# Gated linear attention ahead of a mixture of experts on one core: k scaled on GpSimd, the last two chunks interleaved

## The edit

- `kt` = k times `after` moves from DVE to GpSimd. There it waits for the chunk's `b` scan and for the scores of the chunk before. The loads of q and k wait for `kt` too.
- GpSimd makes all routing constants (some 40 small operations) behind the last chunk instead of between the first eight; the first additions into `w_lo`, which GpSimd issues, come behind them.
- The first loads of slots 1 and 2 take 48 of 64 rows in each half; GpSimd zeroes the rows ahead of them.
- For the last chunk, q is scaled before the chunk ahead of it is masked, the scores go ahead of the part inside that chunk, and own tiles and PSUM banks (`at_last`, `yT_last`, `pa_last`, `yl_last`) hold its results. ACT copies the logits of both chunks ahead of their rows of y.
- PE no longer makes the five filling matmuls at each batch's first and last chunk (`FILL_EDGE`); eight stand behind the attention (`WARM_TAIL`). ACT makes f two chunks ahead before it copies y.

```diff
@@ sync, first loads
                     load_z(0, 0, DP)
                     load_qk(0, 0, DP)
-                    load_z(1, 1, DP)
                     load_v(0, 0)
-                    load_qk(1, 1, DP)
-                    load_z(2, 2, DP)
+                    sp.wait_ge(rows_zeroed, 1)
+                    load_z(1, 1, D)
+                    load_qk(1, 1, D)
+                    load_z(2, 2, D)
...
                     sp.wait_ge(qt_done, n - SLOTS + 1)
+                    sp.wait_ge(kt_done, n - SLOTS + 1)
                     load_qk(n, s, D)
@@ gpsimd
+            nc.gpsimd.memset(zqk[:, 1:SLOTS], 0.0).then_inc(rows_zeroed, 1)
             nc.gpsimd.memset(back[:], 0.0).then_inc(pads_set, 1)
...
                 nc.gpsimd.tensor_copy(total[:, n % NC], after[:, :, 0]).then_inc(total_kept, 1)
-                if n == 0:
-                    levels()
-                if n == 1:
-                    coarse_starts()
-                    coarse_steps()
-                if n > 1:
-                    pool.wait_ge(b_done, n + 1)
...
+                pool.wait_ge(b_done, n + 1)
+                s = n % NC % SLOTS
+                pool.wait_ge(qk_loaded[s], n // NC * (32 * NC // SLOTS) + 32 * (n % NC // SLOTS + 1))
+                if n > 0:
+                    pool.wait_ge(a_done, 2 * n)
+                nc.gpsimd.tensor_tensor(kt[:, n % 2, :, :], zqk[:, s, 2], after[:, :, 1:C + 1], ALU.mult).then_inc(kt_done, 1)
...
+            levels()
+            coarse_starts()
+            coarse_steps()
+            coarse_groups()
+            next_starts()
+            next_steps()
+            next_groups()
+            next_bits()
+            next_ends()
@@ scalar
-                    if older:
-                        y_over(bi if c > 0 else bi - 1, (c - 1) % NC, n - 1)
+                    if older and not (last and c == NC - 1):
                         if splitting:
                             act.wait_ge(w_first_hi, n - PIECE_LAG + 1)
                         if ahead:
                             decay(bi + (c + 2) // NC, (c + 2) % NC)
+                        y_over(bi if c > 0 else bi - 1, (c - 1) % NC, n - 1)
...
                 if last:
                     yT_over(n, True)
-                    y_over(bi, NC - 1, n)
+                    act.wait_ge(y_turned, n)
+                    logits_kept(n - 1, yl)
+                    act.wait_ge(y_turned, n + 1)
+                    logits_kept(n, yl_last)
+                    y_rows(bi, NC - 2, n - 1, yl)
+                    y_rows(bi, NC - 1, n, yl_last)
@@ vector
-                nc.vector.tensor_tensor(kt[:, c % 2, :, :], zqk[:, c % SLOTS, 2], after[:, :, 1:C + 1], ALU.mult).then_inc(kt_done, 1)
                 nc.vector.tensor_tensor(qt[:, c % 2, :, :], zqk[:, c % SLOTS, 1], b[:, :, 1:C + 1], ALU.mult).then_inc(qt_done, 1)
...
+                    masked = at_last if last and c == NC - 1 else at
+                    scores = pa_last if last and c == NC - 1 else pa
+                    if last and c == NC - 2:
+                        dve.wait_ge(a_done, 2 * n + 2)
+                        scaled(bi, c + 1)
@@ tensor
-                if not final and c in (0, NC - 1):
-                    for i in range(FILL_EDGE):
-                        nc.tensor.matmul(pt[:, 0:P], ident[:], ident[:], start=True, stop=True)
...
+                    if final:
+                        scores(pa_last)
...
+                    else:
+                        pe.wait_ge(v_loaded[(NC - 1) % SLOTS], B * (16 * NC // SLOTS))
+                        inside(n, NC - 1, True)
+                        pe.wait_ge(sdec_done, B * (NC - 1))
+                        earlier(n, NC - 1, None, True)
                         pe.wait_ge(least_set, 1)
                         nc.tensor.transpose(pl, least[:, 0:1], ident[:]).then_inc(least_turned, 1)
...
             batches(pe, body)
+            for i in range(WARM_TAIL):
+                nc.tensor.matmul(ps[:, 1, 0:P], ident[:], ident[:], start=True, stop=True)
```

More of the change, by code:

```diff
@@ L41, in build @@
     PER_STEP = 5
-    FILL_EDGE = 5
     STORE_LAG = 5
@@ L47, in build @@
     OH_PART = 6
+    WARM_TAIL = 8
     WARM_WAIT = 7
@@ L238, in build @@
         pt = ps[:, 4, :]
-        py_last = ps[:, 3:5, 0:2 * C]
         pa = [ps[:, 5 + i, :] for i in range(2)]
+        pa_last = [ps[:, 0, :], ps[:, 4, :]]
+        py_last = ps[:, 5:7, 0:2 * C]
         pl = ps[0:1, 0, 0:P]
@@ L246, in build @@
         yl = px[:, 0:NP * (2 * D + E)].rearrange("p (j n) -> p j n", n=2 * D + E)
+        yl_last = ps[:, 3, 0:NP * (2 * D + E)].rearrange("p (j n) -> p j n", n=2 * D + E)
         vt = [ps[:, 0:3, :].rearrange("p a n -> p (a n)"), ps[:, 3:6, :].rearrange("p a n -> p (a n)")]
@@ L268, in build @@
         pads_set = sem("pads_set")
+        rows_zeroed = sem("rows_zeroed")
         wg_loaded = sem("wg_loaded")
@@ L339, in build @@
         levels_made = sem("levels_made")
+        coarse_set = sem("coarse_set")
         levels_set = sem("levels_set")
@@ L391, in build @@
         l_parts = nc.alloc_sbuf_tensor_at("l_parts", [P, NT, NP, E], F32, offset=w_hi_at + 4 * COL_OUT)
+        at_last = nc.alloc_sbuf_tensor_at("at_last", [P, 2, NP, C], F32, offset=w_hi_at + 4 * COL_OUT + 8192)
+        yT_last = nc.alloc_sbuf_tensor_at("yT_last", [P, 2, NP // 2, C], F32, offset=w_hi_at + 4 * COL_OUT + 4096)
         def half(j, a):
@@ L573, in body @@
                     load_v(1, 1)
-                    load_qk(2, 2, DP)
+                    load_qk(2, 2, D)
                     load_v(2, 2)
@@ L668, in next_ends @@
                 made(nc.gpsimd.tensor_scalar(theta[:, 1:2], is_lev[:, 0:1], NOT_FULL, None, ALU.mult))
-                nc.gpsimd.memset(floor_at[:, 0:1], -FLOOR).then_inc(levels_set, 1)
                 nc.gpsimd.memset(floor_at[:, 2:3], FLOOR).then_inc(levels_set, 1)
@@ L692, in coarse_groups @@
                     made(nc.gpsimd.tensor_scalar(last_step[:, kind, :], starts, width[-1], None, ALU.mult))
+                nc.gpsimd.memset(floor_at[:, 0:1], -FLOOR).then_inc(coarse_set, 1)
             def levels():
@@ L808, in yT_over, with y_rows @@
                 act.wait_ge(y_done, n + 1)
-                nc.scalar.copy(yT[:].rearrange("p a i t -> p a (i t)"), py_last if final else py).then_inc(yT_copied, 1)
+                nc.scalar.copy((yT_last if final else yT)[:].rearrange("p a i t -> p a (i t)"), py_last if final else py).then_inc(yT_copied, 1)
             def y_over(bi, c, n):
                 act.wait_ge(y_turned, n + 1)
+                y_rows(bi, c, n, yl)
+                logits_kept(n, yl)
+            def y_rows(bi, c, n, yl):
                 if not isinstance(n, int) or n >= SLOTS:
@@ L816, in y_over, with logits_kept @@
                 nc.scalar.copy(y[:, c % SLOTS, :].rearrange("p (j n) -> p j n", j=NP), yl[:, :, 0:2 * D]).then_inc(y_copied, 1)
+            def logits_kept(n, yl):
                 nc.scalar.copy(l_parts[:, bass.ds(n, 1)].rearrange("p o j e -> p (o j) e"), yl[:, :, 2 * D:2 * D + E]).then_inc(l_kept, 1)
@@ L872, in body @@
                         decay(0, 2)
-                    if splitting:
+                    if splitting and not (last and c == NC - 1):
                         negate_piece(n - PIECE_LAG)
@@ L876, in body @@
                     yT_over(n, True)
-                    y_over(bi, NC - 1, n)
+                    act.wait_ge(y_turned, n)
[4 more added lines that the diff above has]
+                    y_rows(bi, NC - 1, n, yl_last)
+                    act.wait_ge(w_first_hi, n - PIECE_LAG + 1)
+                    negate_piece(n - PIECE_LAG)
                     for c in range(NC - PIECE_LAG, NC):
@@ L901, in body @@
                     if kind == 2:
-                        act.wait_ge(levels_set, 3)
+                        act.wait_ge(levels_set, 2)
                         start_next(theta_spread[2], 1, 1)
@@ L1074, in body @@
                         nc.vector.tensor_reduce(least[:, 0:1], lowest[:], AX.XY, ALU.min).then_inc(least_set, 1)
+                    masked = at_last if last and c == NC - 1 else at
[3 more added lines that the diff above has]
+                        scaled(bi, c + 1)
                     for a in range(2):
                         dve.wait_ge(a_done, 2 * n + a + 1)
-                        nc.vector.tensor_tensor(at[:, a, :, :], pa[a].rearrange("p (h t) -> p h t", t=C),
+                        nc.vector.tensor_tensor(masked[:, a, :, :], scores[a].rearrange("p (h t) -> p h t", t=C),
                                                 causal[:, None, :].to_broadcast([P, NP, C]), ALU.mult).then_inc(at_done, 1)
-                    if more:
+                    if more and not (last and c == NC - 2):
                         scaled(bi + (c + 1) // NC, (c + 1) % NC)
@@ L1089, in _ @@
             ok = dve.value_load(sound[0:1, 0:1], min_val=0, max_val=1)
-            sum_logits(slice(0, NT - 1), NT - 1)
-            sum_logits(slice(NT - 1, NT), NT)
```

(50 more changed lines are left out.)

## The program it belongs to

```python
# attn: B, H, S, D = 4, 8, 768, 48
f = 1 / (1 + exp(-f_logit))
for t in range(S):
    state = f[:, :, t, :, None] * state + einsum('bhd,bhe->bhde', k[:, :, t], v[:, :, t])
    y[:, :, t] = einsum('bhd,bhde->bhe', q[:, :, t], state)

# moe: x = y as (3072, 384); logits = x @ w_gate; the largest logits first, each token to one expert,
# 384 tokens an expert; h = relu(x[mask] @ w1[e]); out[mask] = h @ w2[e]     (F = 1024)
# moe2: h = x @ w_in; out = (h * cos(h)) @ w_out                              (F = 2048)
```

## The kernel as it stood

| what | value |
|---|---|
| time, median of 3 | 838.42 us (837.05 to 838.58) |
| the profiled execution's own time | 843.49 us, its span 841.8 us |
| granted PE clock, mean | 0.972 |
| busy over the span | PE 95%, DVE 57%, ACT 55%, POOL 14% |
| busy from 80 to 100 us | PE 19.54, DVE 19.76, ACT 16.57, POOL 4.72 us of 20 |
| DMA from 80 to 100 us | share 0.92, 249 GB/s |
| scores of chunk 1 and of chunk 23 start at | 19.06 and 128.83 us |
| DMA from 150 to 170 us, from 175 to 195 us | share 0.99 to 1.06; 0 |
| GpSimd copy of 128x4, of 128x192 in the attention | 0.19, 0.34 us |

### One profiled run, no edit

How to read it: one execution, slowest core, us unless ns; L and a number is a source line. 1 busy time by engine, 2 the same in 40 slices (tenths; PEclk the granted TensorE clock), 3 DMA queues, 4 the chain that set the end, 5 groups by cost and what they waited for, 6 DMA issues and landing times.

```text
span 841.8 us, 15676 instructions
## 1 busy us (share of the span) xinstructions
PE 795.9 (95%) x5684; PEld 770.6 (92%) x5684; DVE 483.2 (57%) x974; ACT 467.1 (55%) x889; POOL 117.1 (14%) x200
## 2 busy tenths in 40 slices
PE   4999997786899999999999999999999999999995
PEld 4888886776899999999999999999999999999994
DVE  7999996767226625551763466156426725561662
ACT  3777774546438725941773386268428734942542
POOL 6521222000300020102012000201110120001001
PEclk9999998967899999999999999999999999999998
DMA  9898987910660714343272416144331814250000
GB/s 203 238 260 255 242 233 163 284 33 1 140 201 18 148 57 151 74 77 110 95 140 62 153 21 128 56 149 89 79 126 61 149 56 149 51 98 29 1 1 28
DMA packets 27801, 97.10 MB, mean 115 GB/s; under 512 B 4400, under 2 KB 10544, under 8 KB 25840
## 3 DMA queue, kind: packets, MB, share of 16 engines
q0 software_dynamic: 8480, 40.90, 23.0%
q1 hardware_dynamic: 19280, 55.66, 21.8%
HBM read 87.11 MB, written 9.44 MB: 115 GB/s over the span
## 4 chain that ended last, share of the span: by engine, by line
PE 76%; DVE 5%; issue 1%; ACT 1%; POOL 0%; DMA 0%; DVEq 0%; ACTq 0%; POOLq 0%
PE ps L1494 24%; PE ps L1496 24%; PE ps L1495 24%; PE ps L1417 3%; PE ps L1489 1%; DVE junk L1176 1%; DVE junk L1155 1%; DVE ohl L1250 0%; ACT junk L920 0%; DMA xg<-x_rows,idx 0%; DVE nth L1117 0%; PE ps L1313 0%; DVE Vx L1127 0%; POOL xg L765 0%; DVE at L1077 0%
## 5 line engine op out<-in xcount | busy, mean ns | idle before, releaser
L1494 PE MATMUL ps<-m_hi,w_hi 128*128 128x384 f32 x384 | 130.8, 341 | 0.2 <-DVE m_lo L1275 0.2
L1496 PE MATMUL ps<-w_hi,h_lo 128*128 128x384 f32 x384 | 129.7, 338 | 0.0
L1495 PE MATMUL ps<-w_lo,h_hi 128*128 128x384 f32 x384 | 129.3, 337 | 0.0
L1495 PE MATMUL ps<-m_lo,w_hi 128*128 128x384 f32 x384 | 129.1, 336 | 0.0
L1496 PE MATMUL ps<-m_hi,w_lo 128*128 128x384 f32 x384 | 129.0, 336 | 0.0
L1494 PE MATMUL ps<-w_hi,h_hi 128*128 128x384 f32 x384 | 128.9, 336 | 0.0
L1262 DVE SCALAR_TENSOR_TENSOR h_lo<-ps,h_hi 128x384 fp32r<-128x384 f32 x64 | 35.7, 558 | 152.0 <-ACT h_hi L946 152.0
L946 ACT ACTIVATE h_hi<-ps 128x384 fp32r<-128x384 f32 x64 | 31.5, 492 | 145.6 <-PE ps L1496 145.6
L1282 DVE TENSOR_TENSOR h_lo<-turn,h_hi 128x384 fp32r<-128x384 f32 x128 | 71.0, 555 | 57.6 <-ACT h_hi L969 57.6
L979 ACT ACTIVATE turn<-ps,quarter 128x384 f32<-128x384 f32 x128 | 73.8, 577 | 46.1 <-PE ps L1496 46.0
L973 ACT ACTIVATE turn<-turn 128x384 f32<-128x384 f32 x128 | 67.6, 528 | 42.6 <-DVE turn L1292 42.6
(11 more groups left out here) (241 smaller groups left out, 1539.4 us busy)
## 6 DMA issues: line engine op xcount, KB each, us to landing
w_lo<-in_w_dram POOLq DMA_DIRECT2D x16, 1536.0 KB, 11.0
w_raw<-in_w_dram SPq DMA_DIRECT2D x14, 1536.0 KB, 7.3
zqk<-in_zqk_dram SPq DMA_DIRECT2D x42, 192.0 KB, 3.7
w_raw<-in_wfirst_dram SPq DMA_DIRECT2D x24, 256.0 KB, 4.6
w_lo<-in_wfirst_dram POOLq DMA_DIRECT2D x2, 3072.0 KB, 25.9
vin<-in_vrow_dram SPq DMA_DIRECT2D x24, 192.0 KB, 4.2
x_rows<-y SPq DMA_DIRECT2D x24, 192.0 KB, 4.0
zqk<-in_zqk_dram SPq DMA_DIRECT2D x42, 96.0 KB, 3.8
```

The source lines that it names most:

```text
L1494: nc.tensor.matmul(out, w[0], x[0], start=first, stop=False)
L1495: nc.tensor.matmul(out, w[0], x[1], start=False, stop=False)
L1496: return nc.tensor.matmul(out, w[1], x[0], start=False, stop=last)
```

## Measured

Faster: a run takes 0.81% less time than it did.

| | before | after |
|---|---|---|
| time, median of 13 each, same chip | 837.87 us (836.49 to 842.47) | 830.81 us (828.05 to 836.08) |
| ratio, 95% interval | | 0.9919 [0.9901, 0.9937] |
| profiled execution: its time, its span | 843.49, 841.8 us | 832.48, 830.7 us |
| mean granted PE clock of it | 0.972 | 0.980 |
| b scan of chunk 1 starts | 11.33 us | 11.58 us |

The kernel is 7.06 us (0.8%) faster by the medians. The two profiled executions are 11.1 us apart, since the one of before is longer than all 13 that were timed (843.49 against a median of 837.87); so the traces are used here for where time goes, and the medians for how much.

A forecast was written before the change was run, and what follows sets the result against it. VectorE was taken to bound the kernel up to about 130 us, with TensorE close behind. Chunks 6.6, end 2.5 and start 0.7 us sum to 9.8, taken as 9: 829.5 us, range 824 to 836.

The forecast's parts named there:

- VectorE binds, then TensorE, at 4.69 us a chunk: Attention chunks: without kt VectorE could do about 4.3 us, but TensorE then binds at 4.69 instead of 4.99 us.
- 0.30 us a chunk: Attention, 22 chunks from 19.06 to 128.83 us: 4.69 instead of 4.99 us each, 6.6 us in all.
- The fillers as 0.22 us a chunk: Filling matmuls at batch edges on TensorE: 1.35 us a batch, so removing them was counted as 0.22 us a chunk.
- k on GpSimd takes about 1.3 us beside the masking, and delays no scan: Each chunk: GpSimd's kt, about 1.3 us, runs beside VectorE's masking (1.26 us) and then qt; need not delay the next scan.
- DMA should just do: Attention loads: DMA, at a share of 0.92, carries the same bytes in 4% to 6% less time and just manages.
- The tail, 2.5 us: Last b scan's end to largest logit: reordering the last two chunks takes about 9.7 instead of 12.2 us, 2.5 less.
- The start, 0.7 us: Start of the kernel: the fillers that go gain perhaps 0.7 us.
- "No cost" for the constants and the later additions: Behind attention: constants (about 12 us) and later w_lo additions fall into the routing, DMA idle from about 172 us; no cost.
- GpSimd's kt over 2.5 us by shared reads, the way to the other side: Attention: kt shares reads with VectorE, scans wait, 24 chunks of 5.2 us end at about 842 us; chance of slower 0.11.

## Afterwards

### Why the prediction was right, and where it missed

The prediction was 829.5 us, in a range of 824 to 836; 830.81 us was measured against 837.87 before, 7.06 us faster. The main cause is that the scaling of k left VectorE, in a kernel whose fillers on TensorE had gone too. From chunk 3 to chunk 22 the time fell from 95.56 to 89.31 us, 5.03 to 4.70 us a chunk. With k put back on VectorE alone it was 95.40 us, and the kernel took 838.88 us, as long as before. With the fillers alone put back it was 93.03 us, and the kernel took 838.75 us. By an estimate from the traces, about 2.7 us of the gain up to the largest logit (9.72 us) were lost again behind attention. That the gain up to the largest logit came out as the sum of the forecast had it (9.8 us) is in part luck, as the start brought 1.0 us more than forecast and the end of the attention 1.2 us less. What the forecast lacks is the loss behind attention: it took 9 us for the whole, and 7.06 were measured.

- **VectorE binds, then TensorE, at 4.69 us a chunk: the number right, the second half of the reason not.** TensorE takes 4.67 us from scores to scores in the mean after the change. But VectorE still waits for nothing from 38 to 112 us (19.62 of 20 us busy from 80 to 100), while TensorE waits for the masking five times, 3.0 us in all, where it waited 0.7 us before. VectorE does a chunk in 4.43 us, not 4.3, and in 5.8 us at two batch ends, where a small operation of its own took 1.2 us beside GpSimd: 4.67 in the mean. Both engines are close to their limit, and that the mean falls on TensorE's forecast is luck. TensorE binds once the fillers are put back: VectorE then waits 3.3 us for it in the same stretch.
- **0.30 us a chunk: about right, 0.33.** It is 6.25 us in the 19 chunks from 3 to 22, where the forecast makes 5.7 of them.
- **The fillers as 0.22 us a chunk of the time before: wrong in its reason.** The prediction had read 4.87 us a chunk from one pair of scores and explained the mean of 4.99 by the fillers. Those two figures leave 0.12 us a chunk, not 0.22, and the b scans stand 5.0 us apart in nearly every chunk of the kernel before, with fillers or not, and 5.02 us with k on VectorE and no fillers at all: TensorE's fillers filled time that VectorE left it, as long as VectorE was the limit. Without them chunks 3 to 22 took 0.16 us less with k on VectorE, and 3.7 us less with k on GpSimd. The move of k was worth 2.5 us with fillers and 6.1 us without. So the sum held, and its two terms can't be told apart: each part is worth most when the other is there.
- **k on GpSimd takes about 1.3 us beside the masking, and delays no scan: right in most chunks,** with 1.18 us. What it missed is the small operations: `lowest`, of 24 columns, took 1.2 us instead of 0.15 where it met GpSimd's kt, at two of the four batches' ends.
- **DMA should just do: it did.** Its share rose from 0.92 to 1.07 from 80 to 100 us, and from 38 to 112 us VectorE waited for no load.
- **The tail, 2.5 us: mis-sized, 1.3 us.** In the last chunk q is scaled right behind the b scan, at the same time as k on GpSimd, and took 1.68 us instead of 0.68. The rest of the difference isn't explained.
- **The start, 0.7 us: mis-sized.** It brought 1.7 us net up to chunk 3 (1.94 less 0.25). With the fillers put back, the way from chunk 1 to 3 was 1.6 us longer; in the kernel before TensorE took 2.50 us for the first set. What the fillers gave was small: behind them the scores of chunk 1 took 1.32 us, without them 2.08.
- **"No cost" for the constants and the later additions: the step that failed.** The prediction argued that DMA ends at 172 us and is idle until the gather, so that there is room. There is room for the transfers; but the search for the thresholds runs beside them. The kernel before, with nothing changed but that the additions are issued 17 us later (147.29 us instead of 130.29), took 843.22 us against 838.51, 4.7 us more [0.25% to 0.69%], and VectorE and ScalarE started about 2 us late in two rounds of the search. The changed kernel with these transfers cut to 64 columns had no late start and took 828.12 us; with the additions issued ahead of the constants there was none either, and it took 828.80 us, though TensorE waited 3.10 us for the constants there. In the changed kernel TensorE waited 1.09 us for the constants before its first search. What late additions cost in the changed kernel itself is less well known than in the kernel before, as these two differences of 2 to 3 us come from four executions each.
- **GpSimd's kt over 2.5 us by shared reads, the way to the other side: did not come.** VectorE reads the scores from PSUM while GpSimd works, and the masking took as long as before. It came in small: where both read two tiles of SBUF, one of them waits.

On this last point the Trainium skill, in "SBUF — State Buffer", section "SBUF: two separate sides", says that VectorE and GpSimd share a pair of ports as an exclusive lock, which a VectorE operation takes if it has two SBUF inputs and GpSimd reads SBUF, and that "the other fully blocks". The traces agree: beside GpSimd's kt the scaling of q (two SBUF inputs) took 1.68 us instead of 0.68, and the masking (one input in PSUM) two times 0.64 as ever.

What stays open is why late additions make the engines start late. The search runs as a loop, and each engine reads a flag into a register before it goes round. In the six rounds with the full 2 us of late start, in four kernels, ScalarE starts 3.6 to 3.8 us after VectorE has written that flag; in rounds on time with TensorE at its full clock it is 1.5 to 1.9 us, as soon as TensorE has turned the logits. Where TensorE turns them at a lower clock, the engines wait that long for it anyway, so a late flag would not show. That points at the reading of the flag, but no run changed it, so it is not shown. Load alone isn't it: in the kernel before, DMA had a share of 1.06 from 160 to 165 us and VectorE started on time at 163.38 us. Nor is it the loading of code: in the changed kernel no DMA packet of instructions moves from 145 to 160 us, and the first late start is at 154 us. The late starts came in all four kernels that issue the additions late, at the first or first two rounds of the loop, and in none of the three others that were profiled with the additions early. In the late kernels all three additions are issued one right behind the other (147.29, 148.31 and 149.06 us in the one made from the kernel before), in the early ones the third comes 9.6 us or more behind the first. Whether their queue, the reads of the flag or something else is what waits, no run here tells apart. What part of the loss behind attention is the late starts and what is the granted clock isn't measured either: the clock differs from one execution to the next.

### What to carry to other kernels

When an engine at the limit is relieved, read from the trace what the next engine would do alone, and remove what it does for nothing in the same change: here fillers on TensorE were free under a VectorE limit and cost 3.7 us once k had left VectorE. When the time comes out as forecast, look all the same which engine still waits for which: here VectorE never waited in the middle of the attention, so that its work still set the pace. Work moved to GpSimd should run while VectorE reads PSUM; here a pair of operations that both read two tiles from SBUF took nearly the sum of the two (1.73 us for 1.18 and 0.68). And a transfer that is moved to a time "when DMA is free" has to be looked at against what runs beside it, not only against the engine that needs its data.

### What the runs showed of the hardware

- A GpSimd multiply of two 128x512 f32 tiles took 1.18 us, VectorE's 0.68; a GpSimd memset of 128x3072 f32 took 2.66 us.
- Small operations pay nearly the full length of what they meet: 0.15 us became 1.2 (the 24 columns of `lowest`, beside GpSimd's kt), 0.19 became 1.13 (GpSimd's copy of four columns, beside a b scan with two SBUF inputs).
- With the additions late, VectorE, ScalarE and TensorE all start about 2 us late in a round of the search, 3.6 us after the loop's flag is written, with nothing in the profile that releases them; in the kernel before one moved wait cost 4.7 us, with two such rounds in its trace.
- The first 20 turnings of logit tiles on TensorE took 4.51 us before, at a granted clock of 0.50 (1.2 GHz) for most of it, and 2.38 us at 1.00 (2.4 GHz) after. The eight matmuls that now stand behind attention aren't what decides it: of the other five kernels that have them, two took 2.38 us and three 3.44, 4.04 and 4.04; and the kernel before, with only its additions moved, took 2.38 without them.
